# Attention kernel: the last query tile's matmuls in whole 128-wide tiles, and ranks by two matmuls on a running sum

### What is the reference?

```python
scores = scale * np.matmul(q, k.transpose(0, 1, 3, 2))          # [4, 8, 576, 576]
thresh = np.max(scores, axis=-1, keepdims=True) - tau
scores = np.where(scores >= thresh, scores, -1000000000.0)
scores = scores - np.max(scores, axis=-1, keepdims=True)
attn = np.exp(scores)
attn = attn / (np.sum(attn, axis=-1, keepdims=True) + 1e-09)
attn_out = np.matmul(attn, v)
...
x = attn_out.transpose(0, 2, 1, 3).reshape(2304, 512)
logits = x @ w_gate + modality_bias[modality_id]
e_idx = np.argmax(logits, axis=1)
...
out[mask] = gate_w[mask, None] * (np.maximum(x[mask] @ w1[e], 0.0) @ w2[e])
...
h = x @ w_in
g = h * np.tanh(softplus(h))
return g @ w_out
```

### What was edited?

Five things change. The last tile's transposition of its rest takes 128 columns of `prob` and not 64. Its last products use 128 partitions of v and of the probabilities (those of v beyond 64 are zeros). Its rows matmul takes 128 columns. The move of the sum takes a 128x128 matrix, cut out of a widened identity (identity followed by 64 columns of zeros). And the ranks no longer take five matmuls on `ones`, one for each of the five tiles ahead, but one, on a sum over the tiles ahead that VectorE builds with one windowed reduction; to make room for the window, `oh` grows from 6 to 11 tiles, and two of VectorE's seven steps are put together.

```diff
@@ -53,7 +53,7 @@
 CLEAR_AT = (ROUTE + RANK + 4) // TT + 2
 PIECES = WCOLS // 512
 SPLIT_AT = [c for c in range(LOAD_AT + 4, NS) if not SCATTER_AT <= (c - ROUTE) % PER <= SCATTER_AT + TT][:2 * PIECES]
-ALL_CONSTS = 17
+ALL_CONSTS = 18
 GATE_COL, ID_COL = 0, 1
 YW = DM + 2
 YRING = 4
@@ -124,7 +124,7 @@
     lmax = sb("lmax", [P, TT])
     le = sb("le", [P, TT, E])
     lsum = sb("lsum", [P, TT])
-    oh = sb("oh", [P, TT + 1, E])
+    oh = sb("oh", [P, 2 * TT + 1, E])
     eidx = sb("eidx", [P, TT])
     slotf = sb("slotf", [P, TT])
     chosen = sb("chosen", [P, TT])
@@ -198,10 +198,11 @@
     ends_known = sem("ends_known")
     cleared = sem("cleared")
 
+    ahead_in_p = bterm[:, 0:TT + 1]
     a_bank, b_bank = psum[:, 0:2, 0:HALF], psum[:, 2:4, 0:HALF]
     turn_bank, rest_bank = psum[:, 4:6, :], psum[:, 6, 0:P]
     ot_bank, rank_bank = psum[:, 7, 0:P], psum[:, 7, P:P + (TT + 1) * E]
-    moved = psum[0:REM, 7, P + (TT + 1) * E:P + (TT + 1) * E + 1]
+    moved = psum[:, 7, P + (TT + 1) * E:P + (TT + 1) * E + 1]
     OUT0 = 512 - 4 * HW
     row_bank = psum[:, 7, OUT0:512]
 
@@ -254,6 +255,7 @@
     def gpsimd(pool):
         make_identity(nc, pool, consts, ident, ltri, ones)
         pool.memset(oh[:], 0.0).then_inc(consts, 1)
+        pool.memset(t["zcols"], 0.0).then_inc(consts, 1)
         pool.memset(t["zrow"][:], 0.0).then_inc(consts, 1)
         pool.memset(wx[:], 0.0).then_inc(consts, 1)
         pool.iota(erel[:], pattern=[[1, E]], base=-E, channel_multiplier=0,
@@ -393,10 +395,7 @@
                                  prob[:, w, S + REM + j * P:S + REM + (j + 1) * P], ident[:])
             if n >= 1:
                 pe.wait_ge(rest_out, n)
-            if full:
-                pe.transpose(rest_bank, prob[:, w, QT * P:QT * P + P], ident[:]).then_inc(turned, 1)
-            else:
-                pe.transpose(rest_bank[0:REM, :], prob[:, w, QT * P:S], ident[:]).then_inc(turned, 1)
+            pe.transpose(rest_bank, prob[:, w, QT * P:QT * P + P], ident[:]).then_inc(turned, 1)
 
         def pv(n):
             p, tt = divmod(n, TT)
@@ -427,8 +426,8 @@
                             v = vsb[:, u, VTURN + j * D:VTURN + (j + 1) * D] if h else vsb[:, u, j * D:(j + 1) * D]
                             pr = pt[:, w, j * P + h * D:j * P + (h + 1) * D]
                         else:
-                            v = vsb[0:REM, u, VREST + h * D:VREST + (h + 1) * D]
-                            pr = pt[0:REM, w, 2 * QT * P + h * D:2 * QT * P + (h + 1) * D]
+                            v = vsb[:, u, VREST + h * D:VREST + (h + 1) * D]
+                            pr = pt[:, w, 2 * QT * P + h * D:2 * QT * P + (h + 1) * D]
                         last = pe.matmul(ot_bank[h * D:(h + 1) * D, 0:REM], v, pr, start=(j == 0), stop=(j == QT))
                 last.then_inc(pv_done, 1)
 
@@ -439,22 +438,18 @@
                 pe.wait_ge(wx_done, 4 * HP)
             pe.wait_ge(ot_out, n + 1)
             c = (tt % 2) * 2 * HW
-            m = P if tt < QT else REM
-            last = pe.matmul(row_bank[0:m, c:c + 2 * HW], otsb[:, n % 2, 0:m],
+            last = pe.matmul(row_bank[:, c:c + 2 * HW], otsb[:, n % 2],
                              wx[:, p % HP].rearrange("p h c -> p (h c)"), start=True, stop=True)
             if tt == QT:
                 pe.wait_ge(summed, norms(n + 1))
-                last = pe.matmul(moved, ident[D:P, D:P], rsum[D:P, p % 2, 2 * QT:TPP], start=True, stop=True)
+                last = pe.matmul(moved, t["shift"], rsum[:, p % 2, 2 * QT:TPP], start=True, stop=True)
             last.then_inc(rows_done, 1)
 
         def ranks(b):
             pe.wait_ge(oh_done, b + 1)
-            pe.matmul(rank_bank, ltri[:], oh[:].rearrange("p t e -> p (t e)"), start=True, stop=False)
-            for tt in range(TT):
-                last = pe.matmul(rank_bank[:, (tt + 1) * E:], ones[:],
-                                 oh[:, tt, :].unsqueeze(1).to_broadcast([P, TT - tt, E]),
-                                 start=False, stop=(tt == TT - 1))
-            last.then_inc(rank_done, 1)
+            pe.matmul(rank_bank, ltri[:], oh[:, TT:].rearrange("p t e -> p (t e)"), start=True, stop=False)
+            pe.matmul(rank_bank, ones[:], ahead_in_p.rearrange("p t e -> p (t e)"),
+                      start=False, stop=True).then_inc(rank_done, 1)
 
         for c in range(NS + 1):
             if c < NS:
@@ -642,7 +637,7 @@
                                   row_bank.rearrange("p (t h c) -> p t h c", t=2, h=2),
                                   r.to_broadcast([P, 2, 2, HW]), ALU.mult).then_inc(x_done, 1)
             else:
-                step(dve.reciprocal(rinv[0:REM, TPP:TPP + 1], moved))
+                step(dve.reciprocal(rinv[0:REM, TPP:TPP + 1], moved[0:REM]))
                 r = rinv[0:REM, 2 * QT:2 * TT].unsqueeze(2)
                 dve.tensor_tensor(x[0:REM, b % 2, QT, cols].rearrange("p (h c) -> p h c", h=2),
                                   row_bank[0:REM, 0:2 * HW].rearrange("p (h c) -> p h c", h=2),
@@ -668,14 +663,15 @@
                 note(dve.tensor_reduce(lmax[:], lg[:], AX.X, ALU.max))
             elif k == 3:
                 dve.tensor_tensor(le[:], lg[:], m, ALU.subtract).then_inc(le_done, 1)
-                note(dve.tensor_tensor(oh[:, 0:TT], lg[:], m, ALU.is_equal))
+                step(dve.tensor_tensor(oh[:, TT:2 * TT], lg[:], m, ALU.is_equal))
+                note(dve.tensor_tensor(oh[:, TT:2 * TT], oh[:, TT:2 * TT], er, ALU.mult))
             elif k == 4:
-                note(dve.tensor_tensor(oh[:, 0:TT], oh[:, 0:TT], er, ALU.mult))
+                note(dve.tensor_reduce(chosen[:], oh[:, TT:2 * TT], AX.X, ALU.min))
             elif k == 5:
-                note(dve.tensor_reduce(chosen[:], oh[:, 0:TT], AX.X, ALU.min))
+                note(dve.tensor_tensor(oh[:, TT:2 * TT], chosen[:].unsqueeze(2).to_broadcast(wide), evalid[:], ALU.is_equal))
             elif k == 6:
-                dve.tensor_tensor(oh[:, 0:TT], chosen[:].unsqueeze(2).to_broadcast(wide), evalid[:],
-                                  ALU.is_equal).then_inc(oh_done, 1)
+                window = bass.AP(oh[:].tensor, oh[:].offset, [list(oh[:].ap[0]), [E, TT + 1], [1, E], [E, TT]])
+                dve.tensor_reduce(ahead_in_p, window, AX.X, ALU.add).then_inc(oh_done, 1)
 
         def place(b, k):
 
@@ -687,7 +683,7 @@
                 note(dve.tensor_tensor(lg[:], ranks[:, 0:TT], base8[:].unsqueeze(1).to_broadcast(wide), ALU.add))
                 settled()
                 dve.tensor_tensor(base8[:], base8[:], ranks[:, TT], ALU.add).then_inc(ranks_read, 1)
-                note(dve.tensor_tensor(lg[:], lg[:], oh[:, 0:TT], ALU.mult))
+                note(dve.tensor_tensor(lg[:], lg[:], oh[:, TT:2 * TT], ALU.mult))
             elif k == 1:
                 note(dve.tensor_reduce(slotf[:], lg[:], AX.X, ALU.add))
             elif k == 2:
@@ -1430,8 +1426,9 @@
         base = (nc.sbuf_base + 31) // 32 * 32
         ctx.enter_context(nc.sbuf_tensor("arena", [P, (nc.sbuf_usable_end - base) // 4 - 16], F32))
         sb = placer(nc, base)
+        wide = sb("ident", [P, P + REM])
         t = {"sem": sem, "psum": ctx.enter_context(nc.psum_tensor("psum", [P, 8, 512], F32)),
-             "ident": sb("ident", [P, P]), "ltri": sb("ltri", [P, P]), "ones": sb("ones", [P, P]),
+             "ident": wide[:, 0:P], "shift": wide[:, D:D + P], "zcols": wide[:, P:], "ltri": sb("ltri", [P, P]), "ones": sb("ones", [P, P]),
              "slots": sb("slots", [P, B * TT], U32), "out_ids": sb("out_ids", [P, 2, CT], U32),
              "tab": {"rows": sb("tab_rows", [1, 2, MAXT], I32), "ranks": sb("tab_ranks", [1, 3, E + 1], I32),
                      "lead": sb("tab_lead", [1, 1], I32), "early": sb("tab_early", [1, EARLY], I32),
```

### What does the profiler show before the change?

One profiled execution on the slowest core, in us unless ns is written; L12 is line 12 of the kernel. 1 busy time (PEld: TensorE's weight loads), 2 busy tenths in 40 slices (PEclk: granted clock), 3 DMA queues, 4 the chain that ended last, 5 costly groups with the idle time before them and its releaser, 6 DMA issues.

```text
span 1003.3 us, 17675 instructions
## 1 busy us (share of the span) xinstructions
PE 965.2 (96%) x6176; PEld 803.3 (80%) x6177; DVE 676.2 (67%) x1223; ACT 504.5 (50%) x971; POOL 485.5 (48%) x575
## 2 busy tenths in 40 slices
PE   6999999999998999999999989999999999999995
PEld 4777777777776778888887879988889889888894
DVE  5788888878875551111115498888878888788783
ACT  4666666666665242222235455555545555555542
POOL 3222225866332166400000077676776777777774
PEclk9999999999999999999999999999999999999998
DMA  3212227222211447311125300100100100000000
GB/s 100 71 49 69 75 84 286 79 84 88 75 50 51 159 123 272 88 44 47 44 76 195 121 1 1 32 32 1 33 32 1 50 15 1 32 1 1 32 1 31
DMA packets 21785, 65.85 MB, mean 66 GB/s; under 512 B 3536, under 2 KB 3536, under 8 KB 21456
## 3 DMA queue, kind: packets, MB, share of 16 engines
q1 hardware_dynamic: 14368, 39.90, 11.7%
q0 software_dynamic: 4896, 20.00, 5.7%
q10 hardware_dynamic: 2448, 5.01, 1.7%
HBM read 46.63 MB, written 18.27 MB: 65 GB/s over the span
## 4 chain that ended last, share of the span: by engine, by line
PE 86%; DVE 5%; POOL 4%; issue 3%; ACT 1%; DMA 0%; ACTq 0%; DVEq 0%; POOLq 0%; SPq 0%
PE psum L416 6%; PE psum L1297 6%; PE psum L1299 6%; PE psum L1298 6%; PE psum L1282 6%; PE psum L1280 5%; PE psum L1281 5%; PE psum L373 4%; PE psum L388 4%; PE psum L1000 3%; PE psum L1002 3%; PE psum L1001 3%; PE psum L973 3%; PE psum L975 3%; PE psum L974 3%; PE psum L375 3%
## 5 line engine op out<-in xcount | busy, mean ns | idle before, releaser
L1371 DVE RECIPROCAL rr<-rr 128x384 f32<-128x384 f32 x96 | 244.1, 2542 | 4.9 <-ACT rr L1325 4.9
L497 ACT ACTIVATE prob<-ssb,smin 128x576 f32<-128x576 f32 x144 | 111.6, 776 | 105.1 <-DVE ssb L600 103.7
L1230 POOL TENSOR_TENSOR uu<-uu,ex 128x384 f32<-128x384 f32 x96 | 97.4, 1015 | 111.1 <-ACT uu L1319 110.4
L600 DVE TENSOR_SCALAR_CACHE_REDUCE ssb<-psum,tauk 128x576 f32<-128x576 f32 x144 | 112.6, 815 | 46.9 <-PE psum L376 38.3
L1280 PE MATMUL psum<-x2T_hi,w_in_hi 128*128 128x384 f32 x384 | 130.6, 340 | 1.7 <-DVE x2T_lo L1381 1.7
L1282 PE MATMUL psum<-x2T_hi,w_in_lo 128*128 128x384 f32 x384 | 129.3, 337 | 0.0
L294 POOL TENSOR_TENSOR limit<-smin,margin 128x2 f32<-128x2 f32 (+1 forms) x80 | 57.8, 722 | 147.7 <-DVE ssb L600 147.3
L1281 PE MATMUL psum<-x2T_lo,w_in_hi 128*128 128x384 f32 x384 | 128.8, 335 | 0.0
L1052 DVE TENSOR_TENSOR hT_lo<-psum,hT_hi 128x512 fp32r<-128x512 f32 x38 | 26.3, 691 | 148.1 <-ACT hT_hi L1029 148.1
L1297 PE MATMUL psum<-w_hi,g_hi 128*128 128x512 f32 x288 | 115.3, 400 | 8.7 <-POOL g_lo L1241 6.0
L1299 PE MATMUL psum<-w_hi,g_lo 128*128 128x512 f32 x288 | 114.3, 397 | 0.0
(11 more groups left out here) (206 smaller groups left out, 2212.5 us busy)
## 6 DMA issues: line engine op xcount, KB each, us to landing
qk<-in_qk_dram SPq DMA_DIRECT2D x16, 640.0 KB, 4.2
vsb<-in_v_dram SPq DMA_DIRECT2D x16, 512.0 KB, 3.7
xrow<-xs ACTq DMA_DIRECT2D x17, 288.0 KB, 2.9
ys<-ysb SPq DMA_DIRECT2D x19, 257.0 KB, 3.0
stage<-in_w_in_dram POOLq DMA_DIRECT2D x16, 256.0 KB, 4.0
wa<-in_wa_dram SPq DMA_DIRECT2D x8, 512.0 KB, 7.3
wb<-in_wb_dram SPq DMA_DIRECT2D x8, 512.0 KB, 10.3
xs<-zrow SPq DMA_DIRECT2D x11, 288.0 KB, 2.1
```

The costliest lines, as they stand in the source:

```text
L497: act.activation(prob[:, n % 3, cols], ssb[:, w, cols], ACT.Exp, bias=smin[:, w, h:h + 1], scale=-1.0).then_inc(exp_done, 1)
L600: dve.tensor_scalar(ssb[:, w, h * S:(h + 1) * S].rearrange("p (a q) -> p a q", a=2), b_bank if h else a_bank, factor, BIG, ALU.mult, ALU.m ...
L1371: dve.reciprocal(rr[:, n % 4], rr[:, n % 4]).then_inc(r_done, 1)
```

### How fast was the old version?

| what | value |
|---|---|
| median of 3 runs | 1004.21 us (1004.12 to 1004.76) |
| the profiled execution | 1004.89 us, span 1003.3 us, mean granted clock 0.994 |
| TensorE (PE) busy | 965.2 us, 96% of the span |
| VectorE (DVE) busy | 676.2 us, 67% |
| ScalarE (ACT) busy | 504.5 us, 50% |
| chain that ended last | PE 86%, DVE 5%, POOL 4% |
| VectorE in a choice of experts | 0.20 us for a step on 40 numbers a partition, 0.44 us for a reduction of 160 |

### What was predicted before the run?

The prediction took the matmul engine to bound attention: 5 us from the last tile's shapes plus 3.8 us from the ranks, less some 0.3 us for VectorE, put at 8 us less, gave 996.5 us, between 993.5 and 1001.5 us.

### What happened to the run time?

About level: a run takes 0.19% less time than it did.

The changed kernel took 1002.75 us (median of 12 runs, 1001.89 to 1003.44) and the kernel before, beside it, 1004.78 us. The ratio is 0.9981 with a 95% interval of 0.9972 to 0.9990: 2.0 us or 0.2% faster, where 8 us were forecast. The profiled execution's span is 1000.8 us (before: 1003.3).

What follows compares the result with a forecast made beforehand.

Steps and rivals of the forecast that it cites:

- the shapes: Last tile of each attention pair: whole-tile forms save about 0.3 us a pair, x 16 = 5 us.
- The ranks: Ranks' matmuls: eight of ten passes on ones go, 0.95 us a batch, x 4 batches = 3.8 us less.
- the rows: Rows matmul of the last tile: whole-tile gaps before and after it, 0.24 us less in each of 16 pairs.
- the move: Move of the sum: becomes two 128-wide passes, costing about the same as now, within 0.05 us.
- the rest: Last tile's 64-wide transposition and 64-row last products: changing them gives some 0.1 us more per pair, estimated without a row.
- VectorE's longer chain: Choice of experts: one more 0.20 us step and a longer reduction delay the ranks only in the last batch, some 0.3 us.
- The sum: Whole kernel: all terms together were put at 8 us less.
- The other side: Whole kernel: added costs exceed the shape gains and eat the ranks' gain, about 1007 us; chance of slower 0.04.
- The rival story: Same as the other side: three parts together make the kernel slower, about 1007 us; chance of slower 0.04.
- The wider weight loads: Rival part, TensorE: weight loads of 128 columns instead of 64 help cost more than the shape changes gave; no separate size.
- the gaps at the last tile: Rival part, last tile: these gaps are waits for ScalarE and stay; no separate size.
- The longer VectorE chain: Rival part, choice of experts: with the weight loads it costs more than the shape changes gave; no separate size.

### Why was the prediction wrong?

The forecast was 996.5 us, 8 us faster, on the ground that TensorE bounds the attention phase (295.61 busy of 300 us), so that all that leaves its stream moves the end. The direction was right and the size a quarter: 1002.75 against 1004.78 us, a ratio of 0.9981 (0.9972 to 0.9990). The step that failed is this ground: TensorE's own steps got about as much shorter as forecast, and most of that turned into waits for VectorE, directly or by way of ScalarE.

**The main cause.** VectorE has almost no slack in one round, that of the last tile. The change shortened TensorE's part of this round, and it put one VectorE step more right ahead of it, by merging two steps of the choice of experts. Read over the window, VectorE was busy 245 of 300 us, which looks like room; in the last tile's round of an ordinary pair (one without a choice of experts or ranks) it stood idle 0.43 us before and 0.13 us after. From the first pair's move of the sum to the last pair's, TensorE's own steps got 15 x 0.32 + 3 x 0.86 = 7.4 us shorter, and the clock 2.04 us. Of the 5.3 us between, the shapes lost 3.1: alone they gave 1.74 us there and not 4.8, namely 0.16 us in an ordinary pair, 0.10 to 0.14 in the pairs in which the experts are chosen, nothing in the three pairs with the ranks and 0.11 us too much in the first. The ranks lost 2.3. With the same VectorE work divided so that no step is added ahead of the last tile's round, 2.2 us came back there and the kernel took 1000.93 us, a ratio of 0.9956 (0.9942 to 0.9969) to the kernel before; with VectorE's scaling of the last tile's rows moved up as well it took 999.54 us, a ratio of 0.9946 (0.9933 to 0.9960).

**The last tile's shapes: right on TensorE, more than half of it lost.** I forecast 0.24 us a pair for the rows, nothing for the move and 0.1 us for the rest, about 0.3 us. TensorE's own steps got 0.32 us shorter, partly elsewhere: the rows start 0.11 and not 0.21 us after the last transposition, the next work 0.31 and not 0.39 us after them (0.25 was forecast), the move takes 0.21 us, and the last products 0.73 and not 0.88. The 0.1 us for the transposition of the rest and the products had no row behind it: the first gave nothing (0.17 us to the rows matmul in both kernels), the second 0.15. The step that failed is the next one, 0.3 x 16 = 5 us on the clock. An ordinary pair went from 18.84 to 18.68 us, half of that, because the next pair's products wait for VectorE to scale the last tile's rows, which had ended 0.31 us ahead of their first matmul before and now ends 0.15 us ahead of it. In a pair with ranks the rows wait for ScalarE's copy of the last products, which itself waits behind VectorE, and the shapes gave nothing (20.08 us). With the shapes alone the kernel was 0.13% faster (ratio 0.9987, 0.9978 to 0.9996). With the scaling done earlier the gap ahead of the products fell from 0.47 to 0.34 us, which shows its cause, but an ordinary pair got only 0.10 us of it back.

**The ranks: right on TensorE, nearly all of it lost.** The forecast of 0.95 us a batch was near: 1.33 us became 0.47, a gain of 0.86. I put VectorE's longer chain at 0.3 us, in the last batch alone. That is the step that failed. (The chain itself I had as one more step of 0.20 us and a longer reduction; it was one reduction more, of 0.58 to 0.60 us.) The merged step ahead of the last tile's round cost 0.27 us in batches 1 and 3. In batch 2 it cost 1.30 us, and another 0.56 us came in the pair with the ranks. In the last batch the wait for VectorE behind the ranks, 0.64 us, and the later start took more than the ranks gave, 0.29 us net. Against the shapes alone the ranks' part is worth 0.3 us up to the end of attention (290.90 and 290.60 us from the first pair to the last) and nothing at the end; alone in the old kernel it gave a ratio of 0.9994 (0.9985 to 1.0003).

**The sum.** The terms as they stood, 5 + 3.8 - 0.3, add up to 8.5 us and were put down as 8, which is small beside the miss of 6.

**What I had not thought of: GpSimd.** In batch 2 VectorE's multiplication of 40 numbers took 1.21 us and not 0.20, from 186.59 to 187.80 us, while GpSimd's subtraction ran from 186.47 to 187.74. A copy of five numbers took 1.12 us and not 0.17 beside another such subtraction: it had moved into it because the ranks were done sooner. With GpSimd's work taken out of these two rounds both fell to 0.20 and 0.17 us, the pairs from 19.98 and 19.78 us to 18.96 and 19.22, and the kernel took 1001.28 us, a ratio of 0.9965 (0.9952 to 0.9979). The Trainium skill, page "SBUF — State Buffer", section "Who interferes with whom", says that a VectorE instruction with two SBUF inputs contends with a GpSimd instruction that reads SBUF, and that a copy can too when it runs in a two-port mode; who issues second is blocked until the first ends. The trace agrees in the blocking: multiplication and copy end 0.06 us and 0.03 us behind GpSimd's subtraction. In which mode the copy ran no row shows.

**The other side.** The rival story had three parts. The wider weight loads cost nothing that the rows show (the wide move took 0.21 us against 0.20). That the gaps at the last tile are waits for ScalarE that stay was wrong for ordinary pairs, where the gap ahead of the rows fell from 0.21 to 0.11 us, and came true in the pairs with ranks. The longer VectorE chain was right: waits for VectorE took back nearly all that the ranks gave.

What stays open: what lengthens the pair with the ranks of batch 2 by 0.26 us when the scaling is moved up. That the pairs in which batches 2 and 3 choose their experts get 0.3 us longer then is read as a VectorE instruction of 1.38 us and not 0.95, behind a GpSimd subtraction that starts later, and not tested by a run.

### What carries over to other kernels?

A second engine's slack is to be read in the round that is shortened, not over the phase: VectorE's 18% idle time over 300 us was there, but the next products could start only 0.16 us sooner before they had to wait for it, and that halved a saving of 0.32 us. In a pair that has VectorE work on top there was not even that. So read the slack in the fullest round, and in each kind of pair. Before a step is merged into another, look which round it lands in, and what GpSimd does then; the same step in a round with slack cost nothing. When work on the busiest engine gets shorter, small instructions of the others shift against each other, and a place that was free of a clash can get one.

### What did the runs show of the hardware?

- A VectorE instruction of 0.17 to 0.20 us took over 1.1 us beside one GpSimd instruction of 1.27 us, and ended as that one ended. Both a multiplication of two SBUF tensors and a copy of five 32-bit numbers a partition did so. A comparison of 40 numbers, 0.19 us alone, took 0.59 us behind a GpSimd cast: in the changed kernel from 194.44 to 195.03 us, with the cast from 193.76 to 194.98 us. A longer instruction, the masking of 576 probabilities (0.81 us as a rule), ended 0.6 us behind the end of GpSimd's subtraction whether it took 0.95 or 1.38 us. So what such an instruction loses goes by what is left of GpSimd's when it starts.
- A matmul in 64-wide form was not cheaper here than in 128-wide form by more than 0.01 us. Twenty passes of the last products took 0.88 us with four of them in the 64-row form and 0.73 us with none; the move of one column took 0.20 us as 64x64 and 0.21 us as 128x128. The Trainium skill, page "TensorEngine Tiling (Array Packing)", section "Key Properties", says that a change of the tiling mode drains TensorE. The traces agree in that the two gaps at changes of form went from 0.21 to 0.11 us and from 0.39 to 0.31 us; no run here separates the drain from the rest.
